# Softmax of a group of four units: maximum subtracted by VectorE, one exponential, row sums by VectorE

**Profile.** One profiled execution on the slowest core, in us unless ns is written; L12 is line 12 of the kernel. 1 busy time (PEld: TensorE's weight loads), 2 busy tenths in 40 slices (PEclk: granted clock), 3 DMA queues, 4 the chain that ended last, 5 costly groups with the idle time before them and its releaser, 6 DMA issues.

```text
span 1187.9 us, 21042 instructions
## 1 busy us (share of the span) xinstructions
PE 1149.0 (97%) x9024; PEld 1077.1 (91%) x9024; DVE 442.6 (37%) x812; ACT 413.8 (35%) x1042; POOL 7.6 (1%) x7
## 2 busy tenths in 40 slices
PE   4699999999999999999999999999999999999998
PEld 3699999999999999999999999999999999999997
DVE  3465434334343343333456323232323323232322
ACT  3454334334343343433446222232322223232322
POOL 0000000000000000000001100000000000000000
PEclk9999999999999999999999999999999999999999
DMA  8143212113121122120333001010100101010000
GB/s 277 54 167 135 81 46 72 46 46 116 45 72 46 46 78 68 62 73 2 106 126 127 34 1 54 1 54 1 54 1 15 39 1 54 1 54 1 27 1 26
DMA packets 24348, 68.52 MB, mean 58 GB/s; under 512 B 2624, under 2 KB 2752, under 8 KB 24256
## 3 DMA queue, kind: packets, MB, share of 16 engines
q1 hardware_dynamic: 19648, 51.39, 12.5%
q10 hardware_dynamic: 4608, 15.80, 3.9%
HBM read 54.59 MB, written 12.58 MB: 57 GB/s over the span
## 4 chain that ended last, share of the span: by engine, by line
PE 93%; ACT 2%; DVE 1%; issue 1%; ACTq 0%
PE h_ps L297 14%; PE h_ps L295 14%; PE h_ps L296 14%; PE acc_ps L318 8%; PE acc_ps L320 8%; PE acc_ps L327 8%; PE acc_ps L319 8%; PE acc_ps L328 8%; PE acc_ps L326 7%; PE att_ps L280 1%; ACT probs L416 1%; PE att_ps L260 1%; PE att_ps L267 1%; PE att_ps L287 1%; DVE act_tmp L599 1%
## 5 line engine op out<-in xcount | busy, mean ns | idle before, releaser
L295 PE MATMUL h_ps<-x_hi,w_hi 128*128 128x384 f32 x1024 | 346.2, 338 | 5.5 <-DVE x_lo L586 4.7
L297 PE MATMUL h_ps<-x_hi,w_lo 128*128 128x384 f32 x1024 | 345.2, 337 | 0.0
L296 PE MATMUL h_ps<-x_lo,w_hi 128*128 128x384 f32 x1024 | 344.4, 336 | 0.0
L443 ACT ACTIVATE act_tmp<-h_ps 128x384 f32<-128x384 f32 x256 | 125.9, 492 | 513.2 <-PE h_ps L297 513.1
L295 PEld LDWEIGHTS h_ps<-x_hi,w_hi 128*128 128x128 f32 x1024 | 193.3, 189 | 12.6 <-DVE x_lo L586 5.7
L296 PEld LDWEIGHTS h_ps<-x_lo,w_hi 128*128 128x128 f32 x1024 | 193.4, 189 | 4.8
L297 PEld LDWEIGHTS h_ps<-x_hi,w_lo 128*128 128x128 f32 x1024 | 193.3, 189 | 0.0
L318 PE MATMUL acc_ps<-g_hi,w_hi 128*128 128x384 f32 x512 | 179.6, 351 | 0.0
L599 DVE SCALAR_TENSOR_TENSOR act_tmp<-act_tmp,sb_sb 128x384 f32<-128x384 f32 x128 | 79.1, 618 | 256.9 <-ACT act_tmp L443 256.9
L597 DVE TENSOR_TENSOR act_tmp<-h_ps,act_tmp 128x384 f32<-128x384 f32 x128 | 71.3, 557 | 273.5 <-ACT act_tmp L443 273.5
L320 PE MATMUL acc_ps<-g_hi,w_lo 128*128 128x384 f32 x512 | 172.2, 336 | 0.0
(11 more groups left out here) (62 smaller groups left out, 698.8 us busy)
## 6 DMA issues: line engine op xcount, KB each, us to landing
qkv_sb<-qkv_in SPq DMA_DIRECT2D x93, 320.0 KB, 4.2
w_raw<-w_in ACTq DMA_DIRECT2D x28, 512.0 KB, 3.2
x_scratch<-y SPq DMA_DIRECT2D x8, 768.0 KB, 3.6
x_raw<-x_scratch SPq DMA_DIRECT2D x8, 768.0 KB, 5.9
out<-y SPq DMA_DIRECT2D x7, 768.0 KB, 4.2
w_raw<-w_in SPq DMA_DIRECT2D x2, 512.0 KB, 7.3
qkv_sb<-w_in ACTq DMA_DIRECT2D x2, 512.0 KB, 7.0
out<-y SPq DMA_DIRECT2D x3, 256.0 KB, 2.0
```

What stands on the lines that cost most here:

```text
L295: pe.matmul(h, wh, x_hi[:, k], start=(i == 0), stop=False, skip_group_check=True)
L296: pe.matmul(h, wh, x_lo[:, k], start=False, stop=False, skip_group_check=True)
L297: mm = pe.matmul(h, wl, x_hi[:, k], start=False, stop=(i == KD - 1), skip_group_check=True)
L443: nc.scalar.activation(act_tmp[:, m % 2], h_ps[:, m % 2, 0:TILE], ACT.Tanh if second(T0) else ACT.Relu).then_inc(act_done, 1)
```

**Starting point.**

| quantity | before |
|---|---|
| time, median of 3 runs | 1188.28 us (1187.81 to 1188.57) |
| the profiled execution's own time | 1189.67 us |
| its span in the trace | 1187.9 us |
| TensorE busy with products | 1149.0 us, 97% of the span |
| TensorE loading weights (overlaps) | 1077.1 us, 91% |
| VectorE busy | 442.6 us, 37% |
| ScalarE busy | 413.8 us, 35% |
| chain that ended last | TensorE 93%, ScalarE 2%, VectorE 1%, issue 1% |
| TensorE idle on its own queue's waits for the probabilities | 20.7 us: 14.9 in 8 waits and 5.8 in 2 |

**Computes.**

```python
scores = scale * np.matmul(q_c, k_full.transpose(0, 1, 3, 2))
scores = scores - np.max(scores, axis=-1, keepdims=True)
a = np.exp(scores)
a = a / (np.sum(a, axis=-1, keepdims=True) + 1e-09)
out[:, :, c_start:c_end] = np.matmul(a, v_full)
...
h = x @ w_in                      # first layer
r = np.maximum(h, 0.0)
g = s * (r * r) + b
x = g @ w_out
...
h = x @ w_in                      # second layer
g = h - np.tanh(h)
out = g @ w_out
```

**Patch.** VectorE subtracts the row maximum from the unscaled scores while it copies them from PSUM to the probabilities' buffer in SBUF (in the order unit, head, key). ScalarE then takes one exponential over the 512 columns of the group, in place, with the scale, instead of eight over 64 columns that each also accumulated a row sum and were spread over two steps. VectorE takes the row sums of the probabilities ahead of adding epsilon and taking the reciprocal. The small product that made the negated, scaled maximum is gone. The waits are moved with the work.

```diff
@@ -79,7 +79,6 @@
         probsT = sbuf("probsT", [P, QUAD, P])
         mixed = sbuf("mixed", [P, QUAD, 2, HDIM])
         peak = sbuf("peak", [P, QUADS, 2, QUAD])
-        neg_max = sbuf("neg_max", [P, QUADS, 2, QUAD])
         den = sbuf("den", [P, QUADS, 2, QUAD])
         den_eps = sbuf("den_eps", [P, QUADS, 2, QUAD])
         rden = sbuf("rden", [P, QUADS, 2, QUAD])
@@ -107,7 +106,8 @@
         scores_ready = sem("scores_ready")
         scores_masked = sem("scores_masked")
         peak_found = sem("peak_found")
-        peak_scaled = sem("peak_scaled")
+        scores_shifted = sem("scores_shifted")
+        den_summed = sem("den_summed")
         probs_exp = sem("probs_exp")
         den_added = sem("den_added")
         den_inverted = sem("den_inverted")
@@ -262,7 +262,7 @@
                 mm.then_inc(scores_ready, 1)
 
             def quad_transpose(A, v):
-                pe.wait_ge(probs_exp, 2 * (QUADS * A + v + 1))
+                pe.wait_ge(probs_exp, QUADS * A + v + 1)
                 for i in range(QUAD):
                     mm = pe.transpose(turned_at(A, v)[:, i // 2, i % 2],
                                       probs[:, v % P_SLOTS, i].rearrange("p h k -> p (h k)"), ident[:])
@@ -406,17 +406,10 @@
                     act.wait_ge(down_done, M * (TILES - 1) + n - M + 1)
                 nc.scalar.activation(w_hi[:, n % M], raw, ACT.Copy).then_inc(w_hi_ready, 1)
 
-            def quad_exp(A, v, half):
-                sl = v % P_SLOTS
-                if half == 0:
-                    act.wait_ge(peak_scaled, QUADS * A + v + 1)
-                    wait(act, probsT_ready, QUADS * A + v - 1)
-                for i in range(2 * half, 2 * half + 2):
-                    for hd in range(2):
-                        ins = nc.scalar.activation(probs[:, sl, i, hd], scores_at(A, v)[:, hd, i], ACT.Exp,
-                                                   scale=SCALE, bias=neg_max[:, v, hd, i:i + 1],
-                                                   accum_out=den[:, v, hd, i:i + 1])
-                ins.then_inc(probs_exp, 1)
+            def quad_exp(A, v):
+                p = probs[:, v % P_SLOTS].rearrange("p u h k -> p (u h k)")
+                act.wait_ge(scores_shifted, QUADS * A + v + 1)
+                nc.scalar.activation(p, p, ACT.Exp, scale=SCALE).then_inc(probs_exp, 1)
 
             def quad_copy(A, v, T=None):
                 act.wait_ge(context_turned, QUADS * A + v + 1)
@@ -477,9 +470,7 @@
                         activate(T, T0, s)
                         split_g(T, T0, s)
                     if attend and s in S_STEPS:
-                        quad_exp(T + 1, S_STEPS[s], 0)
-                    if attend and s - 1 in S_STEPS:
-                        quad_exp(T + 1, S_STEPS[s - 1], 1)
+                        quad_exp(T + 1, S_STEPS[s])
                     if attend and s in X_STEPS:
                         quad_copy(T + 1, X_STEPS[s], T)
                     n = None if w_first is None or s >= M or s < w_step else w_first + s - w_step
@@ -499,17 +490,14 @@
                 act.wait_ge(context_copied, -(-(k + 1) * G // QUAD))
                 split_x_slice(k)
 
-            quad_exp(0, 0, 0)
-            quad_exp(0, 0, 1)
+            quad_exp(0, 0)
             split_w_first(0)
-            quad_exp(0, 1, 0)
+            quad_exp(0, 1)
             quad_copy(0, 0)
-            quad_exp(0, 1, 1)
             split_x_first(0)
             split_w_first(1)
             quad_copy(0, 1)
-            quad_exp(0, 2, 0)
-            quad_exp(0, 2, 1)
+            quad_exp(0, 2)
             split_x_first(1)
             quad_copy(0, 2)
             split_x_first(2)
@@ -559,10 +547,17 @@
                 dve.wait_ge(scores_masked, QUADS * A + v + 1)
                 nc.vector.tensor_reduce(peak[:, v], sc, mybir.AxisListType.X, ALU.max).then_inc(peak_found, 1)
                 dve.wait_ge(peak_found, QUADS * A + v + 1)
-                nc.vector.tensor_scalar(neg_max[:, v], peak[:, v], -SCALE, None, ALU.mult).then_inc(peak_scaled, 1)
+                wait(dve, probsT_ready, QUADS * A + v - 1)
+                wait(dve, den_summed, QUADS * A + v - 1)
+                nc.vector.tensor_tensor(probs[:, v % P_SLOTS].rearrange("p u h k -> p h u k"), sc,
+                                        peak[:, v].unsqueeze(3).to_broadcast([P, 2, QUAD, KEYS]), ALU.subtract)\
+                    .then_inc(scores_shifted, 1)
 
             def quad_invert(A, v):
-                dve.wait_ge(probs_exp, 2 * (QUADS * A + v + 1))
+                dve.wait_ge(probs_exp, QUADS * A + v + 1)
+                nc.vector.tensor_reduce(den[:, v], probs[:, v % P_SLOTS].rearrange("p u h k -> p h u k"),
+                                        mybir.AxisListType.X, ALU.add).then_inc(den_summed, 1)
+                dve.wait_ge(den_summed, QUADS * A + v + 1)
                 nc.vector.tensor_scalar(den_eps[:, v], den[:, v], EPS, None, ALU.add).then_inc(den_added, 1)
                 dve.wait_ge(den_added, QUADS * A + v + 1)
                 nc.vector.reciprocal(rden[:, v], den_eps[:, v]).then_inc(den_inverted, 1)
```

**Estimate beforehand.** TensorE, busy 97% of the span, was taken to set the time, so only its waits for the probabilities count. Gains of 8.8 + 2.7 + 2 = 13.5 us gave 1174.8 us, range 1171.0 to 1178.5.

**After the run.** The edit saved 1.3% of the run time.

| | before | after |
|---|---|---|
| time, median of 4 runs each | 1188.42 us (1187.81 to 1189.43) | 1172.39 us (1172.05 to 1173.06) |
| profiled execution, its own time | 1189.67 us | 1172.55 us |
| span in the trace | 1187.9 us | 1170.7 us |
| TensorE busy with products | 1149.0 us (97%) | 1145.7 us (98%) |
| VectorE busy | 442.6 us | 471.5 us |

The ratio is 0.9865, with a 95% interval of 0.9848 to 0.9882: 16.0 us faster by the medians, 17.2 us by the two traces. ScalarE lost 43.5 us of work and VectorE gained 28.9 us; neither number is the gain. The gain has to be read from what TensorE waits for.

The account below looks back on a forecast made before the run.

Parts of the forecast that it names:

- Where TensorE has two up products to hide the softmax, the wait goes: Tiles 1 to 6: mask to exponential takes about 2.4 us, hidden by two up products of about 4 us.
- The six waits are worth their idle time, 8.8 us: Tiles 1 to 6, first group: the six transpose waits go, 11.9 - 3.1 = 8.8 us gained.
- Tile 0 gains 2.7 us, because a part comes back as a wait for weights: Tile 0: 3.1 us wait nearly gone, halved clock worth 1.7 us gone, 2 us given back; net 2.7.
- The 2 us that it gave back for weights: Tile 0: up product 3 comes before its weight split on ScalarE and VectorE in step 1; 2 us lost.
- The prologue gains 2 us: Prologue: shorter chain for three groups, with row sums, weight splits and x slices between; 2 of 8.8 us of waits.
- The added 1.2 us of VectorE work per group is hidden in steady tiles: Steady tiles: row sum and subtraction add 1.2 us per group; probsT copy and g_lo have over 1 us slack.
- The way to slower, 1204 us: VectorE slack absent: 24 groups each stall TensorE 1.2 us, 29 us against 13.5 gained; slower given 0.02.

**Why the prediction was right.**

The forecast was 1174.8 us in a range of 1171.0 to 1178.5, and the kernel took 1172.39 us against 1188.42.

**The main cause.** TensorE sets the time and runs its products in a fixed order; before the change it stood still at the transpose of the probabilities of the first attention group of each tile: 8.8 us in six waits in tiles 1 to 6, and 3.1 us in tile 0. In those steps no down product runs, so only the up products cover the softmax. The second half of the exponentials was queued on ScalarE behind step 1's activation, which VectorE had to answer, and the two halves were 2.35 us long together. The change makes this chain shorter in both ways: one 0.63 us exponential in place of the eight, and nothing in between. All seven waits are gone, and the six steady tiles ran 10.6 us shorter by the traces, two thirds of the 16.0 us. Two runs bear out the chain from either side. With the eight old exponentials kept but moved together, the kernel took 1176.98 us, and the six stalls were gone. With the new exponential cut in two and its second half put behind step 1 again, it took 1176.75 us, and the six stalls were back at 0.25 us each instead of 1.47. Each of the two, the place or the length alone, gets some 11 of the 16 us, so they overlap. The busy time that ScalarE was freed of (43.5 us) is not what ended the six stalls: in the first of these runs all of it was still there. The shorter chain does count in the prologue, where all eight exponentials of the first and third group already ran in one piece: it took 33.71 us with them, and with the new form 30.67 us whole and 30.49 us cut in two.

**Where TensorE has two up products to hide the softmax, the wait goes.** Right. The forecast put the chain from mask to exponential at 2.4 us, against about 4 us of cover. In tile 1 it took 2.40 us (118.19 to 120.59), started 0.4 us behind the scores' end because VectorE was still at the step's activation, and was complete 1.4 us before the transpose began.

**The six waits are worth their idle time, 8.8 us.** This term was too small: they measured 10.6 us (8.81 in tiles 1 to 5, 1.77 in the sixth). A stall costs TensorE 0.2 to 0.3 us beyond its idle time, as the kernel with the new exponential cut in two shows too: 0.25 us idle, 0.56 us longer per tile. The lines of tile 1 show 0.22 of it. A product starts 0.17 us behind the one ahead of it while that one's record still runs, and a stall breaks this overlap; and the first product behind the transposes then starts 0.41 us behind them instead of 0.36.

**Tile 0 gains 2.7 us, because a part comes back as a wait for weights.** Right in size, 2.76 us, but partly by luck. The 3.1 us stall and the halved clock behind it went (0.56 of full speed over 3.9 us before, full speed there now): 3.27 us from start to start and 1.55 us, 4.8 us together, as the forecast had it. The 2 us that it gave back for weights were 1.3 us: up product 3 stood 1.1 us for their low part, the only wait left behind 40 us, and lost the overlap. Another 0.6 us, which the forecast did not have, came back as a slower start: in the traced execution tile 0's scores took 1.18 us instead of 0.86, and the products behind them came slowly until 43.30, where before full speed began with the scores. In the kernels with the sum taken twice and with the exponential cut in two this slow start is absent, so it is not a fixed price of the change.

**The prologue gains 2 us.** Too small: 3.04 us. Waits for the probabilities there fell from 8.8 to 3.8 us, and the waits for x_lo, for the weights and for the scaled context grew from 6.4 to 9.1 us (4.7 + 0.8 + 0.9 to 5.4 + 1.9 + 1.8). That the added VectorE work makes part of these later waits is shown by the row sum taken twice: they grew again by 1.4 us, and the prologue by 1.43. Of the growth, 0.5 us is only TensorE's speed: in this execution the three products ahead of the wait for weights ran 0.17 us apart (from 21.23) instead of 0.32, so that this wait was 1.89 us; in the two runs of the new form in which these products ran slowly it was 1.35 us. The forecast had 2 us as net of such terms without pricing each; which of them it had too high is not shown.

**The added 1.2 us of VectorE work per group is hidden in steady tiles.** Right. With the row sum taken twice, another 0.69 us in each of 24 groups, no wait appeared behind 60 us and the stages behind the first scores grew by 2.05 us, 1.43 of it in the prologue; 24 exposed sums would be 16.6 us. The way to slower, 1204 us, needed the opposite.

The terms as measured, 10.6, 2.8 and 3.0, make 16.4 us against 13.5 forecast; the medians differ by 16.0. The traces' 17.2 us holds a further 0.75 us, by which the first load landed earlier. All three terms were at or below what was measured, so the forecast lay 2.4 us too high, inside its range. The Trainium skill ("TensorE: Matmul & The Clock Gate", section "Single matmul latency") has a warm product take about 166 ns beyond its streaming time. The records agree with that figure, 0.33 us long with 0.17 us between starts, but the profile models the ends of products, so only the spacing of the starts is measured here.

**What to carry to other kernels.**

Look for the producer's work that was split across steps: it is in time where the consumer has much to do in between, and late where it has less (here the first steps of each tile, where no down product runs). Joining the pieces, or making them shorter, each took most of the stall; adding both gave slack instead of an exact fit. Price such a change by the consumer's waits, place by place, and not by the busy time that moves between engines, which here was 43.5 us off one and 28.9 us onto another for 16 us.

**What the runs showed that I had not expected.**

**A stall costs more than its idle time.** Tiles 1 to 5 took 76.97 us each before and 75.20 after, 1.76 us for a listed idle of 1.47; with 0.25 us of idle they took 75.77. Measure a stall from start to start: the listed idle time leaves out the overlap that it breaks.

**In these traces the granted clock says full speed until its first fall, whatever the speed.** In the kernel before, the stretch table has 1.00 in the prologue:

```profile
40.00:44.00 4.00, 2.65 (x8) 2.65 (x9) 2.25 (x3) 2.03 (x4) 0.00 (x0) 1.00 0.37 131
```

But its timeline there shows products 0.32 us apart, and 0.17 later:

```profile
43.44 0.52 PE L295 MATMUL h_ps<-x_hi,w_hi 128*128 128x384 f32 x1
43.76 0.52 PE L296 MATMUL h_ps<-x_lo,w_hi 128*128 128x384 f32 x1
...
46.50 0.33 PE L296 MATMUL h_ps<-x_lo,w_hi 128*128 128x384 f32 x1
46.67 0.34 PE L297 MATMUL h_ps<-x_hi,w_lo 128*128 128x384 f32 x1
```

The kernel after has 0.50 in the same place, at the same spacing, because its clock had been up once (products 0.17 us apart from 21.23, a recorded fall at about 23.0 us):

```profile
36.00:40.00 4.00, 2.44 (x8) 2.44 (x9) 2.25 (x3) 2.24 (x4) 0.00 (x0) 0.50 0.37 131
```

So the mean clock of 0.999 before and 0.991 after does not say that the change slowed the clock. In the prologue the spacing of like products is the reading to trust.

**A stall of 3.1 us was followed by a halved clock and stalls of 1.4 to 1.5 us were not.** The old exponentials joined leave 1.44 us of stall in tile 0, up to 49.55, and its granted clock reads 1.00 behind it. That trace records no fall anywhere, so the reading alone shows nothing; the products 0.17 us apart do:

```profile
49.00:51.00 2.00, 1.46 (x10) 1.46 (x11) 0.62 (x1) 1.31 (x6) 0.00 (x0) 1.00 0.00 0
```

```profile
50.57 0.33 PE L318 MATMUL acc_ps<-g_hi,w_hi 128*128 128x384 f32 x1
50.74 0.33 PE L319 MATMUL acc_ps<-g_lo,w_hi 128*128 128x384 f32 x1
```

The 1.89 us stall in tile 0 of the kernel with the exponential cut in two left the clock up as well. But the length of one stall does not decide it: in the same trace a wait of 1.83 us at the end of the prologue was followed by a fall to 0.50, with products 0.32 us apart from 38.64 to 41.52. Ahead of that wait TensorE had been busy for 1.16 of the 2 us from 34 to 36, ahead of the 1.89 us stall all the time from 42.76 on.
